# Six equal token blocks in the first layer, attention twenty units ahead, attention units of 112 columns

**Profiler page.** One profiled execution on the slowest core, in us unless ns is written; L12 is line 12 of the kernel. 1 busy time (PEld: TensorE's weight loads), 2 busy tenths in 40 slices (PEclk: granted clock), 3 DMA queues, 4 the chain that ended last, 5 costly groups with the idle time before them and its releaser, 6 DMA issues.

```text
span 1017.4 us, 17685 instructions
## 1 busy us (share of the span) xinstructions
PE 1009.2 (99%) x5956; PEld 961.2 (94%) x5956; DVE 608.1 (60%) x1197; ACT 489.4 (48%) x1215; POOL 481.5 (47%) x595
## 2 busy tenths in 40 slices
PE   9999999999999999999999999999999999999998
PEld 9899999999999988888888889999999999999998
DVE  7865455454555444444534547668667866686665
ACT  6643343443444333343433427557555755575552
POOL 6646456456477555554312812626352626262222
PEclk9999999999999999999999999999999999999999
DMA  8435132223233232312114267755755575556531
GB/s 193 108 110 124 57 100 76 87 73 100 88 105 89 84 99 70 101 64 90 47 47 148 86 249 230 285 171 156 248 165 160 157 234 171 157 156 205 158 104 49
DMA packets 129887, 132.27 MB, mean 130 GB/s; under 512 B 80129, under 2 KB 100482, under 8 KB 129282
## 3 DMA queue, kind: packets, MB, share of 16 engines
q1 hardware_dynamic: 128546, 130.90, 42.8%
q10 hardware_dynamic: 1248, 0.20, 0.1%
HBM read 101.19 MB, written 29.88 MB: 129 GB/s over the span
## 4 chain that ended last, share of the span: by engine, by line
PE 92%; POOL 2%; issue 1%; DVE 1%; ACT 0%; DVEq 0%; POOLq 0%; ACTq 0%
PE ps_v L1526 14%; PE ps_g L1526 14%; PE acc L1562 14%; PE acc L1632 5%; PE acc L1633 5%; PE acc L1634 5%; PE ps_t L1482 3%; PE ps_y L1504 3%; PE ps_x L1610 2%; PE ps_x L1612 2%; PE ps_x L1611 2%; PE ps_y L1610 2%; PE ps_y L1611 2%; PE ps_y L1612 2%; PE ps_y L1509 2%
## 5 line engine op out<-in xcount | busy, mean ns | idle before, releaser
L736 POOL TENSOR_TENSOR xh<-stage,xh 128x384 fp32r<-128x384 f32 x96 | 98.7, 1048 | 200.9 <-ACT xh L975 199.8
L1562 PE MATMUL acc<-xh,arena 128*128 128x384 f32 (+1 forms) x756 | 169.1, 366 | 0.2 <-DVE xh L1221 0.2
L1526 PE MATMUL ps_g<-xh,arena 128*128 128x384 f32 (+1 forms) x756 | 168.2, 366 | 0.2 <-DVE hid L1210 0.2
L1526 PE MATMUL ps_v<-xh,arena 128*128 128x384 f32 (+1 forms) x756 | 168.3, 366 | 0.0
L1526 PEld LDWEIGHTS ps_g<-xh,arena 128*128 128x128 f32 x756 | 132.7, 188 | 12.0 <-DVE arena L1205 0.5
L1562 PEld LDWEIGHTS acc<-xh,arena 128*128 128x128 f32 x756 | 132.5, 188 | 11.7 <-DVE xh L1221 0.6
L1526 PEld LDWEIGHTS ps_v<-xh,arena 128*128 128x128 f32 x756 | 132.7, 188 | 11.4
L869 ACT COPY dec<-ps_t 64x128 f32<-64x128 f32 x172 | 44.7, 260 | 150.8 <-PE ps_t L1477 149.7
L911 ACT CAST xh<-hid 128x384 fp32r<-128x384 f32 (+1 forms) x84 | 46.9, 559 | 116.0 <-DVE hid L1216 113.8
L1633 PE MATMUL acc<-arena,xh 128*128 128x384 f32 x276 | 92.2, 334 | 0.0
L1632 PE MATMUL acc<-arena,xh 128*128 128x384 f32 x276 | 92.2, 334 | 0.0
(11 more groups left out here) (258 smaller groups left out, 2389.3 us busy)
## 6 DMA issues: line engine op xcount, KB each, us to landing
arena<-w_parts SPq DMA_DIRECT2D x160, 384.0 KB, 3.5
w_parts<-xh SPq DMA_DIRECT2D x24, 512.0 KB, 2.6
raw<-in_r SPq DMA_DIRECT2D x24, 192.0 KB, 2.8
raw<-in_v SPq DMA_DIRECT2D x24, 192.0 KB, 3.6
w_down<-xh SPq DMA_DIRECT2D x12, 384.0 KB, 2.6
dec<-y SPq DMA_DIRECT2D x4, 1152.0 KB, 7.9
arena<-w_down SPq DMA_DIRECT2D x4, 1152.0 KB, 8.1
out<-raw SPq DMA_DIRECT2D x24, 192.0 KB, 3.7
```

Of the source, the lines that this page charges most:

```text
L736: pool.tensor_tensor(h_part(p, u, 1), sig[:, u, :], h_part(p, u, 0).bitcast(f32), ALU.subtract).then_inc(hlo2_done, 1)
L1526: last = pe.matmul(out_ap, lhs, rhs, start=(done == 0), stop=(done == total - 1))
L1562: last = pe.matmul(acc[m][:, 0:tokens(n)], x, z, start=(f == 0 and e == 0), stop=(f == NF - 1 and e == 2), skip_group_check=True)
```

**Old kernel.**

| what | before |
|---|---|
| time, median of 3 runs | 1019.35 us (1019.22 to 1019.91) |
| profiled execution's own time | 1019.24 us |
| span of the profiled execution | 1017.4 us |
| TensorE matmul busy | 1009.2 us (99%) |
| TensorE weight load busy | 961.2 us (94%) |
| VectorE busy | 608.1 us (60%) |
| ScalarE busy | 489.4 us (48%) |
| GpSimd busy | 481.5 us (47%) |
| chain that ended last | TensorE 92%, GpSimd 2% |

**Task.**

```python
def _attn_ref(r, k, v, w, u):           # 4 batches, 8 heads, 768 tokens, head size 48
    for t in range(S):
        kt, vt, rt = (k[:, :, t], v[:, :, t], r[:, :, t])
        cur = np.einsum('bhd,bhe->bhde', u[None] * kt, vt)
        y[:, :, t] = np.einsum('bhd,bhde->bhe', rt, state + cur)
        state = w[None, :, :, None] * state + np.einsum('bhd,bhe->bhde', kt, vt)

def _moe_ref(x, w_gate, w_val, w_out, rms_g):     # 3072 tokens, 384 -> 1536 -> 384
    rms = np.sqrt(np.mean(x * x, axis=-1, keepdims=True) + 1e-06)
    xn = x / rms * rms_g
    g = xn @ w_gate
    silu = g * (1.0 / (1.0 + np.exp(-g)))
    return (silu * (xn @ w_val)) @ w_out

def _moe2_ref(x, w_gate, w_val, w_out):           # same sizes
    return (1.0 / (1.0 + np.exp(-(x @ w_gate))) * (x @ w_val)) @ w_out
```

**Patch.** The first layer runs in six blocks of 512 tokens. Twenty units of attention lie in the opening instead of sixteen, with the schedules of all engines beside it moved accordingly; the preparation of the second layer's weights starts at chunk 8, and its twelve row blocks all fall into the last block. Units use 112 instead of 128 columns (two heads, 64 + 48) in transposes and in the increment of the state. The warm-up is six float32 matmuls instead of four and eight rounded ones. SyncE reads the flag before it waits for the last stores.

```diff
--- before
+++ after
@@ -11,6 +11,7 @@
...
 HP = 64
+HW = HP + D
 US = CS * PAIRS
...
@@ -18,10 +19,10 @@
...
 FIRST_HEADS = (slice(0, 2), slice(2, 4), slice(4, H))
-WARM_UP = 4
+WARM_UP = 6
 WCH = 9 * P
-BLOCKS = (384, 384, 384, 384, 512, 512, 512)
+BLOCKS = (512,) * 6
 FIRST = tuple(sum(BLOCKS[:j]) for j in range(len(BLOCKS) + 1))
...
@@ -64,8 +65,9 @@
...
 LAST_STARTS = (2, 3, 0, 4, 5, 1)
-LEAD = 16
+LEAD = 20
 CHUNKS_AHEAD = LEAD // PAIRS
+FIRST_PREP = 8
...
@@ -266,15 +267,11 @@
...
-        def begun(at, later):
-
-            return begins.get(at - later - 1) if at - later - 1 < 3 * NF - 3 else begins.get(at - later)
-
         def scores_at(at):
-            return begun(at, 1)
+            return begins.get(at - 1)
         def outputs_at(at):
-            return begun(at, 2)
+            return begins.get(at - 2)
...
@@ -285,9 +282,7 @@
...
         def ended_before(at, later):
-
-            return chunk_ended_at(at - later - 1) if at - later - 1 < 2 * NF - 6 else \
-                chunk_ended_at(at - later) if at - later >= 2 * NF - 6 else None
+            return chunk_ended_at(at - later)
...
@@ -501,38 +496,38 @@
...
             load_weights(2)
-            load_chunk(3)
-            load_chunk(4)
+            for c in range(3, 6):
+                load_chunk(c)
             load_weights(3)
+            load_chunk(6)
             load_weights(4)
-            load_chunk(5)
+            load_chunk(7)
             for m in range(5, NF):
+                if m == 9:
+                    load_chunk(8)
                 load_weights(m)
-            load_chunk(6)
+            load_chunk(9)
             load_part(0)
-            for c in range(5, NC):
+            for c in range(FIRST_PREP, NC):
                 j = block_of(c) - 1
-                i = 2 * (c - 6)
+                i = 2 * (c - FIRST_PREP)
                 if c + 2 < NC:
                     load_chunk(c + 2)
+                if (i + 2) % 4 == 0 and i + 2 < NPREP:
+                    load_part((i + 2) // 4)
+                for n in (i, i + 1):
+                    store_part(n)
                 if c * P == FIRST[j + 1]:
                     store_y1(j - 1)
-                if c >= 6:
-                    if (i + 2) % 4 == 0 and i + 2 < NPREP:
-                        load_part((i + 2) // 4)
-                    if i == NPREP:
-                        load_rows(0)
-                        load_rows(1)
-                    for n in (i, i + 1):
-                        store_part(n)
-                        if n >= NPREP:
-                            load_rows(n - NPREP + 2)
+            load_rows(0)
+            load_rows(1)
             sp.wait_ge(xs_turned, NC)
...
             load_input(0)
-            store_y1(NB1 - 2)
-            for i in range(NPREP + 4, NPREP + NF):
+            for i in range(NPREP, NPREP + NF):
                 store_part(i)
+                if i == NPREP + 1:
+                    store_y1(NB1 - 2)
                 if i + 2 < NPREP + NF:
...
@@ -563,10 +558,9 @@
...
                 store_out(NSB - 1, c)
+            general = needs_general(sp)
             for c in range(CB2):
                 sp.wait_ge(stored[c], 16 * NSB)
-
-            general = needs_general(sp)
             with sp.If(general > 0):
...
@@ -595,10 +589,11 @@
...
             pool.memset(kT[:, :, :, :], 0.0).then_inc(pads_done, 1)
+            pool.memset(rT[:, :, :], 0.0).then_inc(pads_done, 1)
             pool.memset(stat[:, 3:4], -0.5).then_inc(pads_done, 1)
...
             pool.memset(y_eps[:, DM:DM + 1], (EPS * DM) ** 0.5).then_inc(pads_done, 1)
-            pool.wait_ge(pads_done, 7)
+            pool.wait_ge(pads_done, 8)
...
@@ -761,62 +756,77 @@
...
             scale(4)
-            pool.wait_ge(wlo_dve, 1)
-            norm_factor(3)
-            split_weights(2)
             start_bonus(4)
             weigh_bonus(4)
+            norm_factor(3)
             finish_bonus(4)
-            split_weights(4)
             scale(5)
-            split_weights(6)
+            pool.wait_ge(wlo_dve, 1)
             norm_factor(4)
+            split_weights(2)
             start_bonus(5)
             weigh_bonus(5)
+            finish_bonus(5)
+            scale(6)
+            split_weights(4)
+            norm_factor(5)
+            start_bonus(6)
+            weigh_bonus(6)
+            split_weights(6)
+            finish_bonus(6)
+            scale(7)
             split_weights(8)
-            finish_bonus(5)
+            norm_factor(6)
+            start_bonus(7)
+            weigh_bonus(7)
             split_weights(10)
-            for c in range(5, NC):
-                i = 2 * (c - 6)
-                if c > 5:
+            finish_bonus(7)
+            scale(8)
+            norm_factor(7)
+            start_bonus(8)
+            weigh_bonus(8)
+            part_sums(0)
+            part_sums(1)
+            for c in range(FIRST_PREP, NC):
+                i = 2 * (c - FIRST_PREP)
+                if c > FIRST_PREP:
                     start_bonus(c)
                     weigh_bonus(c)
-                if c >= 6:
-                    part_lo(i)
+                part_lo(i)
                 if c < NC - 1:
...
                     part_sums(i + 2)
-                if c >= 6:
-                    finish_bonus(c)
-                    part_lo(i + 1)
+                finish_bonus(c)
+                part_lo(i + 1)
                 norm_factor(c)
...
                     part_sums(i + 3)
-            part_lo(NPREP + 4)
+            for f in range(5):
+                part_lo(NPREP + f)
+            input_sums(0, 0, 4)
             part_lo(NPREP + 5)
+            input_sums(0, 4, 6)
             part_lo(NPREP + 6)
-            input_sums(0, 0, 4)
-            part_lo(NPREP + 7)
-            input_sums(0, 4, 6)
             input_part_lo(0, 0)
             input_part_lo(0, 1)
-            part_lo(NPREP + 8)
+            part_lo(NPREP + 7)
             input_sums(0, 6, 7)
             input_part_lo(0, 3)
+            part_lo(NPREP + 8)
             input_part_lo(0, 5)
...
             input_part_lo(0, 7)
+            part_lo(NPREP + 10)
             input_part_lo(0, 8)
             input_sums(0, 9, 11)
+            part_lo(NPREP + 11)
             input_part_lo(0, 9)
-            part_lo(NPREP + 10)
             input_part_lo(0, 11)
...
             input_part_lo(0, 14)
-            part_lo(NPREP + 11)
             for p in range(PAIRS2):
...
@@ -865,9 +875,9 @@
...
                 for e in range(2):
-                    rows = slice(e * HP, (e + 1) * HP)
+                    rows = slice(e * HP, e * HP + D)
                     act.copy(kT[rows, a % RING, e, :], src[rows, 0:P])
-                act.copy(rT[:, a % RING, :], src[:, P:2 * P]).then_inc(turned_read, 1)
+                act.copy(rT[0:HW, a % RING, :], src[0:HW, P:2 * P]).then_inc(turned_read, 1)
...
@@ -986,13 +996,16 @@
...
                     split_weights(slice_at(at))
-                if a is not None and a >= 6 * PAIRS and a % 2:
-                    part_hi(2 * (a // PAIRS - 6) + a % PAIRS // 2)
+                if a is not None and a >= FIRST_PREP * PAIRS and a % 2:
+                    part_hi(2 * (a // PAIRS - FIRST_PREP) + a % PAIRS // 2)
+                f, odd = divmod(at - 3 * NF * (NB1 - 1), 2)
+                if 0 <= f < NF and not odd:
+                    part_hi(NPREP + f)
...
             load_first(act, 1, k)
-            act.wait_ge(pads_done, 7)
+            act.wait_ge(pads_done, 8)
             act.activation(junk[:, 0:1], stat[:, 4:5], ACT.Sigmoid)
...
@@ -1003,7 +1016,7 @@
...
                     read_turned(q)
-                if q in (6, 10, 14):
+                if q in (6, 10, 14, 18):
                     mean_square(q // 4 - 1)
...
@@ -1011,11 +1024,11 @@
...
                     split_first((5, 7, 8).index(q))
-                if q in (9, 13):
+                if q in (9, 13, 17):
                     input_hi_attention(q // 4 - 2)
...
                     split_weights(1)
-            input_hi_attention(2)
+            input_hi_attention(3)
             split_weights(2)
...
@@ -1026,8 +1039,6 @@
...
                 late = n - (N1 - NF)
-                if 0 <= late < NF - 4:
-                    part_hi(NPREP + 4 + late)
                 if 3 <= late < 8:
...
@@ -1114,10 +1125,8 @@
...
             dve.memset(w_col[:, :], 1.0).then_inc(w_ones, 1)
-            dve.memset(zero[:, :], 0.0).then_inc(zeroed, 1)
+            dve.memset(zero[:, :], 0.0)
             dve.memset(one[:, :], 1.0)
-            dve.wait_ge(zeroed, 1)
-            dve.tensor_copy(h_hi[:, 0, 0:P], zero[:, 0:1].broadcast_to([P, P])).then_inc(zeroed, 1)
             dve.wait_ge(w_in[0], 16)
...
@@ -1162,9 +1171,9 @@
...
                 elif a < PAIRS:
-                    dve.wait_ge(pads_done, 7)
+                    dve.wait_ge(pads_done, 8)
                 for e in range(2):
-                    rows, cols = slice(e * HP, (e + 1) * HP), slice(e * D, (e + 1) * D)
```

(43 more changed lines are left out.)

**Effect.** The edit hardly moved the run time (+0.38%).

The changed kernel takes 1023.08 us (median of six runs, 1021.30 to 1024.14) against 1019.19 us for the kernel before beside it; the ratio is 1.0038, 95% interval 1.0027 to 1.0048. It is 0.4% slower, and the whole interval lies above 1. The profiled execution took 1022.54 us with a span of 1020.7 us, 3.3 us more than the span before.

What follows compares the result with a forecast made beforehand. The prediction took TensorE to bound the kernel where the change acts. Its terms, 3.5 - 0.5 + 1.5 + 0.5 = 5 us saved, gave 1014.3 us, range 1011.3 to 1017.8.

Steps and rivals of the forecast that it cites:

- Nine products of 384 against nine of 512 tokens: First layer's blocks: three blocks of 512 tokens replace four of 384, cutting TensorE's product time; 3.5 us saved.
- Four units moved into the opening at the same price: Opening: four attention units cost about 1.5 us each there as beside the layer, but VectorE is 90% busy; 0.5 us lost.
- Two transposes and the increment with 112 columns: Attention units: a shorter stationary operand shortens two transposes and the increment over 96 units; 1.5 us saved, at most some 5.
- The sum: Whole kernel: larger blocks, moved units, narrower columns, warm-up and flag, 3.5 - 0.5 + 1.5 + 0.5 = 5 us saved.
- Warm-up and flag: Kernel's start and end: the shorter warm-up and the flag read before the last waits save 0.5 us together.
- The rival that the prediction named: Opening and second layer's entry: VectorE and GpSimd hold TensorE up, about 3 and 5 us, ending at 1022 us; slower: 0.08.
- Twelve instead of eight row preparations in the last block: Last block: extra load on VectorE and GpSimd, named only in the case for a slower kernel; no term in the sum.

**Why the prediction was wrong.**

The main cause of the measured outcome: putting four more attention units ahead of the layer made GpSimd's late keys of chunk 4 visible to TensorE. These keys stood in GpSimd's program behind a wait for another chunk's normalised values. TensorE waited 5.3 us for them, its clock fell to half, and the layer started 12.9 us later; without the wait it started 6.2 us later. With the keys moved ahead of that wait and nothing changed but GpSimd's order, the kernel took 1016.44 us instead of 1023.08. The second cause is the last block, where twelve row preparations instead of eight went through one buffer, in places 4.1 us apart instead of 6.1: ScalarE waited for their stores and TensorE lost 4.0 us. With a second buffer alone the kernel took 1019.84 us. With both mended (the mended kernel below) it took 1012.29 us, 7 us under the kernel before, a gain larger than the 5 us forecast. So the steps that failed are the two waits that the forecast's sum put at nothing.

Point by point:

- **Nine products of 384 against nine of 512 tokens, 3.5 us saved.** This held. In the chain before, from 40 to 110 us, 20 of 21 groups of 384 take 1.56 to 1.60 us and one 1.80, mean 1.58; after, most groups of 512 take 2.04 to 2.08, as such groups did before. 144 groups of 1.58 less 108 of 2.07 is 4.0 us.
- **Four units moved into the opening at the same price, 0.5 us lost.** This step failed. The pace of the old opening (220 records in 27 us) was taken as the price of more of it. The pace came out nearly right by luck: a unit leaves fourteen records and not the twelve that were counted, which by this pace is 1.7 us and not 1.5. In the mended kernel it takes 35.8 us from the first transpose to the layer instead of 29.1, so 6.7 us for four units and one more chunk of the layer's input to turn; beside the layer the same costs about 6.4 us (4 x 1.52 and 0.33). The price of the work held. What failed is that it leaves out from where the next unit's inputs come, and when: the wait and its slow clock cost 6.9 us. The trace of before had it: unit 16, the first of the four, waited 0.4 us for GpSimd's keys at 39.79 us although it stood behind two groups of layer products. Without these two groups that wait is nearly 4 us, and 6.7 us from the place that unit 16 would have had in that opening, before the clock is added. The prediction watched VectorE, as it was 90% busy. GpSimd's own wait of 2.61 us did end with VectorE's result, but with VectorE's work left as it was and GpSimd's order changed TensorE's wait went away.
- **Two transposes and the increment with 112 columns, 1.5 us saved.** The size held roughly (1.1 us between medians, 1.9 us between traces when the 128 columns were put back in the mended kernel), the mechanism in part: two increment records advance the chain by 0.24 us instead of 0.26, while a transpose takes 0.11 with either width.
- **The sum.** Behind the start of the layer the mended kernel wins 13.0 us. The units taken out (6.4), the larger blocks (4.0) and the increment (1.6) make 12.0 of them; the last 1.0 us isn't accounted for.
- **Warm-up and flag, 0.5 us.** After, the first unit is turned at 6.41 us instead of 6.85. From the second layer's first product to the end of the span it takes 409.2 us instead of 409.9. Neither was changed alone, so it isn't shown that the warm-up and the flag did this.
- **The rival that the prediction named: waits in the opening (3 us) and at the entry to the second layer (5 us) make the kernel slower, 1022 us.** It was the nearest account and had 0.08. The opening was the right place, but its wait and slow clock cost 6.9 us. The second wait came in the last block, 39 us ahead of the second layer, and cost 4.0 us. The reason given (too much work on VectorE and GpSimd) was wrong: in the mended kernel the same work causes no such wait. That 1022 lies near the measured 1023 is thus partly luck. What both waits hang on is the order of instructions: GpSimd's ahead of unit 16, and the preparations on ScalarE, each behind a store.
- **Twelve instead of eight row preparations in the last block, nothing in the sum.** This step failed too: it cost 4.0 us. The places for the preparations are two groups apart, 4.1 us (2 x 2.04), while one preparation after the other takes 4.3 us from cast to cast when the store is waited for (563.63, 567.95 and 572.30 us). Before they were 6.1 us apart and behind the rounding of the hidden block. With the second buffer alone, at the new places and in the new order, the wait was gone; whether the old places or the old order alone would have done it wasn't tested.

The Trainium skill, Perfetto Trace Analysis, section "Tensor Engine Instruction", says that ScalarE, VectorE and GpSimd work off their queues strictly in order. The traces agree: GpSimd's keys stood behind 2.61 us of another instruction's wait, and once they were put ahead of it they were written at 30.86 us instead of 36.55.

**What to carry to other kernels.**

When work is moved from a place where it is covered to one where it isn't, list for its first piece what each engine does ahead of the inputs, in program order, and take the cover off: a wait of 0.4 us behind 3.4 us of products is a wait of 4 us without them, and it became 5.3 us here, as the place moved further up in the opening too. A busy share of 90% didn't point to the loss here; an engine 76% busy was late (GpSimd, 20.41 of 27 us in the opening before), because it was given the urgent work behind a wait for something else. A chain of steps that share one buffer with a store in it has a period of its own, and the places it is put into must be further apart than that: here 4.3 us stood against places 4.1 us apart, and with places 6.1 us apart, behind the urgent rounding instead of ahead of it, TensorE had not waited.

**What the runs showed of the hardware.**

Two gaps of TensorE cost more than their length here. The wait of 5.3 us was followed by work at a granted clock of 0.50 (1.2 GHz) that cost another 1.6 us; in the execution with the second buffer, whose opening has the same instructions, the same wait was followed by 3.1 us of such cost (12.79 us from unit 16 to the layer, against 9.68 without the wait). The shorter wait of 1.90 us in the last block was followed by windows at 0.85 and 0.81 and 1.91 us of slower products. How much a gap costs thus differs from one execution to the next; the changed kernel's times spread over 2.8 us, though that the clock makes this spread isn't shown. The Trainium skill, TensorE: Matmul & The Clock Gate, Part 1, calls the number of slow products after a kernel's start run-variable for one and the same kernel. What the traces show is behind a gap and not at a start, and it varies in the same way: 1.6 and 3.1 us for the same instructions.
